# A VectorE sum of the activation slices handed to GpSimd in the two second matmuls

## What was changed

In both second matmuls, from the seventeenth slice on (n % 72 >= 16), GpSimd makes the fourth sum (`t4 = b21 - t2`) and VectorE only the other three. A new semaphore, `g_pool_summed`, tells ScalarE of it. `sums_done(n)` gives how many sums VectorE and GpSimd have made once slice n is done. In GpSimd's program the last slice's sum of the first layer stands between the sums of the next weights' first and second parts.

```diff
 SLOTS = 6
+
+
+SHARED = 2 * NP
+
+
+def sums_done(n):
+
+    layer, i = divmod(n, HALF1)
+    shared = layer * (HALF1 - SHARED) + max(0, i + 1 - SHARED)
+    return 4 * (n + 1) - shared, shared
...
         x_pool_summed = sem("x_pool_summed")
+        g_pool_summed = sem("g_pool_summed")
...
+            def sum_g(n):
+
+                _, _, b21, _, _, t2, t4 = g_quarters(n)
+                pool.wait_ge(g_summed, sums_done(n)[0])
+                nc.gpsimd.tensor_tensor(t4, b21, t2, ALU.subtract).then_inc(g_pool_summed, 1)
+
...
             for p in range(NP):
                 sum_w(1, p)
+            for n in range(SHARED, HALF1 - 1):
+                sum_g(n)
             sum_w(2, 0)
+            sum_g(HALF1 - 1)
             sum_w(2, 1)
...
             for p in range(NP):
                 sum_w(3, p)
+            for n in range(HALF1 + SHARED, N1):
+                sum_g(n)
...
             def round_g(n):
-                act.wait_ge(g_summed, 4 * (n + 1))
+                by_vector, by_pool = sums_done(n)
+                act.wait_ge(g_summed, by_vector)
+                if n % HALF1 >= SHARED:
+                    act.wait_ge(g_pool_summed, by_pool)
                 nc.scalar.activation(g_hi[slot(n)][:], g_raw[slot(n)][:], ACT.Copy).then_inc(g_rounded, 1)
...
             def sum_g(n):
 
-                before = 4 * n
+                before = sums_done(n - 1)[0] if n else 0
...
                 nc.vector.tensor_tensor(t2, b22, b12, ALU.subtract).then_inc(g_summed, 1)
-                dve.wait_ge(g_summed, before + 3)
-                nc.vector.tensor_tensor(t4, b21, t2, ALU.subtract).then_inc(g_summed, 1)
+                if n % HALF1 < SHARED:
+                    dve.wait_ge(g_summed, before + 3)
+                    nc.vector.tensor_tensor(t4, b21, t2, ALU.subtract).then_inc(g_summed, 1)
```

## The program it belongs to

```python
def _moe_ref(x, w_in, w_out):          # first layer
    h = x @ w_in                       # (4608, 512) @ (512, 2048)
    g = h * (1.0 / (1.0 + np.exp(-h)))
    return g @ w_out                   # (4608, 2048) @ (2048, 512)

def _moe2_ref(x, w_in, w_out):         # second layer
    h = x @ w_in
    g = h * np.clip(h + 3.0, 0.0, 6.0) / 6.0
    return g @ w_out

def reference(**kwargs):
    ...
    x = attention(q, k, v)             # (4608, 512)
    x = _moe_ref(x=x, **moe_kwargs)
    return _moe2_ref(x=x, **moe2_kwargs)
```

## Where the time went without the edit

| what | value |
|---|---|
| time, median of 3 runs | 1654.12 us (1651.66 to 1654.45) |
| the profiled execution's own time | 1651.09 us |
| its span in the trace | 1649.3 us |
| TensorE matmul, busy | 1618.1 us (98%) |
| VectorE, busy | 1299.6 us (79%) |
| ScalarE, busy | 739.2 us (45%) |
| GpSimd, busy | 379.6 us (23%) |
| chain that ended last, by engine | TensorE 87%, VectorE 7%, GpSimd 3%, DMA 1%, ScalarE 1% |

### Its profile

The page is one execution under the profiler, slowest core; times in us unless marked ns, Lnnn a source line. Parts: engine busy times, 40 slices in busy tenths (PEclk is TensorE's granted clock), DMA queues, the critical chain, the costliest instruction groups (busy, mean ns, idle before and its releaser), DMA issues.

```text
span 1649.3 us, 33470 instructions
## 1 busy us (share of the span) xinstructions
PE 1618.1 (98%) x13970; PEld 1588.6 (96%) x13970; DVE 1299.6 (79%) x1981; ACT 739.2 (45%) x956; POOL 379.6 (23%) x495
## 2 busy tenths in 40 slices
PE   8799999999999999999999999999999999999998
PEld 8799999999999899999999999999999899999998
DVE  7786777677677898888888877777777899988896
ACT  4454444344334555555555434444444434433342
POOL 5866544442004300000003611111116200000000
PEclk9899999999999999999999999999999999999999
DMA  9446554565245433333335433333335433333431
GB/s 231 125 152 190 179 170 138 175 180 156 106 157 191 167 129 129 128 129 128 128 128 181 152 128 129 128 128 133 137 140 206 155 126 133 133 134 136 140 133 65
DMA packets 140311, 240.58 MB, mean 146 GB/s; under 512 B 49537, under 2 KB 75137, under 8 KB 140161
## 3 DMA queue, kind: packets, MB, share of 16 engines
q1 hardware_dynamic: 90416, 222.33, 39.1%
q10 hardware_dynamic: 49744, 16.13, 3.9%
HBM read 134.61 MB, written 103.81 MB: 145 GB/s over the span
## 4 chain that ended last, share of the span: by engine, by line
PE 87%; DVE 7%; POOL 3%; DMA 1%; ACT 1%; issue 0%; SPq 0%; DVEq 0%
PE acc L677 4%; PE acc L679 4%; PE acc L678 4%; PE zw L677 4%; PE zw L678 4%; PE zw L679 4%; PE xy L677 4%; PE zw L755 4%; PE zw L756 4%; PE zw L757 4%; PE acc L755 4%; PE acc L756 4%; PE acc L757 4%; PE att L677 3%; PE att L678 3%; PE att L679 3%
## 5 line engine op out<-in xcount | busy, mean ns | idle before, releaser
L1084 ACT ACTIVATE g_hi<-g_raw 128x1792 fp32r<-128x1792 f32 x144 | 244.1, 1695 | 151.5 <-DVE g_raw L1355 151.4
L1365 DVE TENSOR_TENSOR g_lo<-g_raw,g_hi 128x1792 fp32r<-128x1792 f32 x144 | 291.3, 2024 | 3.6 <-ACT g_hi L1084 3.5
L579 POOL TENSOR_TENSOR w_raw<-w_raw 128x256 f32<-128x256 f32 x32 | 32.2, 1007 | 508.0 <-DMA w_raw<-in_moe_w_in_dram 327.3
L1078 ACT ACTIVATE g_raw<-g_raw 128x1024 f32<-128x1024 f32 x72 | 76.1, 1058 | 106.5 <-DMA g_raw<-hidden 106.4
L607 POOL TENSOR_TENSOR kv_stage<-kv_stage 72x256 f32<-72x256 f32 x104 | 87.0, 836 | 134.0 <-DMA kv_stage<-in_v_dram 82.6
L1331 DVE SCALAR_TENSOR_TENSOR h_buf<-h_relu,h_buf 128x1024 f32<-128x1024 f32 x56 | 73.5, 1313 | 51.2 <-ACT h_relu L1105 49.9
L1105 ACT ACTIVATE h_relu<-h_buf,half 128x1024 f32<-128x1024 f32 x56 | 64.5, 1152 | 83.3 <-DVE h_buf L1323 83.2
L1349 DVE TENSOR_TENSOR g_raw<-g_raw 128x256 f32<-128x256 f32 x144 | 63.0, 438 | 49.1 <-ACT g_raw L1078 34.1
L1323 DVE TENSOR_TENSOR h_buf<-zw,u 128x512 f32<-128x512 f32 x72 | 49.5, 689 | 61.8 <-PE zw L679 61.7
L677 PE MATMUL xy<-xr_hi,w_hi 128*128 128x256 f32 x288 | 92.4, 321 | 1.6 <-DVE h_buf L1323 1.4
L677 PE MATMUL att<-xr_hi,w_hi 128*128 128x256 f32 x288 | 82.0, 285 | 2.5 <-DVE w_lo L1455 1.4
(11 more groups left out here) (247 smaller groups left out, 6514.8 us busy)
## 6 DMA issues: line engine op xcount, KB each, us to landing
hidden<-h_buf SPq DMA_DIRECT2D x144, 512.0 KB, 2.9
g_raw<-hidden SPq DMA_DIRECT2D x144, 512.0 KB, 3.3
first_layer_t<-y_out SPq DMA_DIRECT2D x18, 512.0 KB, 4.6
x_raw<-first_layer_t SPq DMA_DIRECT2D x9, 1024.0 KB, 6.1
out_dram<-y_out SPq DMA_DIRECT2D x18, 512.0 KB, 4.7
w_raw<-in_moe_w_in_dram SPq DMA_DIRECT2D x16, 512.0 KB, 6.2
w_raw<-in_moe_w_out_dram SPq DMA_DIRECT2D x16, 512.0 KB, 5.7
kv_stage<-in_v_dram SPq DMA_DIRECT2D x56, 144.0 KB
```

Source lines behind the costliest of these rows:

```text
L1078: nc.scalar.activation(h, h, ACT.Silu).then_inc(g_active, 1)
L1084: nc.scalar.activation(g_hi[slot(n)][:], g_raw[slot(n)][:], ACT.Copy).then_inc(g_rounded, 1)
L1365: nc.vector.tensor_tensor(g_lo[slot(n)][:], g_raw[slot(n)][:], g_hi[slot(n)][:].bitcast(fp32), ALU.subtract)\
```

## Expected

The prediction took TensorE as the bound where the change acts; 48 us less VectorE work was worth 0, and the seam between the layers added 0 to +2 us, giving 1654.6 us, range 1651.2 to 1658.2.

## Measured

The edit hardly moved the run time (+0.34%).

The kernel became slower. Its median went from 1652.84 us (13 runs, 1650.43 to 1654.45) to 1658.23 us (13 runs, 1656.35 to 1660.29), both timed side by side: a ratio of 1.0034, 95% interval [1.0026, 1.0042], or +5.4 us. The profiled execution of after took 1659.61 us (span 1657.8 us), at the long end of its runs, and that of before 1651.09 us (span 1649.3 us), so the two traces lie 8.5 us apart where the medians lie 5.4 us apart.

A forecast was written before the change was run, and what follows sets the result against it.

The forecast's parts named there:

- TensorE as the bound: From the seventeenth slice on, TensorE was said to be busy for all of 40 us in a stretch of 40, with 335 matmuls.
- the steady part worth nothing: Away from the seam, VectorE's saving was given a worth of 0 and GpSimd's latency hidden behind the next slice's load.
- VectorE's 48 us less: In both second matmuls, 112 moved sums at 0.425 us were to take 48 us of busy time from VectorE.
- the seam between the layers: Where the first layer's last slice meets the next weights: last split 3 to 4 us later, just in time, costing 0 to +2 us.
- The way to the other side: Late split and VectorE work queued behind it delay the next layer's first chunks 3 to 5 us: about 1658 us, chance 0.17.

## Looking back

### Why the prediction was wrong

The prediction was no change, 1654.6 us with a range up to 1658.2 us; the kernel took 1658.23 us, against 1652.84 us before: +5.4 us, ratio 1.0034 [1.0026, 1.0042]. The forecast stood on 1654.12 us, the median of the first three runs of the kernel before, so its range had room for a cost of 4.1 us.

**The main cause.** The last slice of the first layer's second matmul reaches TensorE too late, because GpSimd makes its fourth sum between the sums of the next layer's first and second weight parts, and ScalarE rounds the second weight part ahead of the slice. The split of the slice into its high and low parts starts at 900.95 us, in place of 893.55; TensorE stands still for 3.2 us, and its clock falls behind that. With only the fourth sums of the first layer's last two slices on GpSimd the kernel took 1657.83 us, 1.0032 [1.002, 1.0044] of before, the whole cost of the change. With all but the last slice's sum on GpSimd it took 1653.02 us, 1.0004 [0.9995, 1.0013], and with all of them there but the last one behind both weight parts 1653.92 us, 1.0007 [0.9998, 1.0016].

**TensorE as the bound, and the steady part worth nothing: right as far as was measured.** From the seventeenth slice on the prediction gave both the saving on VectorE and the latency on GpSimd a worth of zero. TensorE has 336 matmuls in 40 us after, 335 before, and with the second layer's 56 sums alone on GpSimd the kernel took 1651.98 us, 1.0000 [0.9991, 1.0008].

**VectorE's 48 us less: too large, and without effect.** Its busy time fell by 22.9 us. The prediction let GpSimd's sum grow to 2.5 us where it meets a split of VectorE, but left the split at 2.02 us; on average the 144 splits took 2.11 us. GpSimd's sum and VectorE's split start together, and one of them pays. Four lines of the kernel after, GpSimd and VectorE for one slice and then for the next:

```profile
871.11 0.74 POOL L616 TENSOR_TENSOR g_raw<-g_raw 128x256 f32<-128x256 f32 x1 [3.98 <-DVE g_raw L1378]
...
875.06 2.45 POOL L616 TENSOR_TENSOR g_raw<-g_raw 128x256 f32<-128x256 f32 x1 [3.21 <-DVE g_raw L1378]
...
871.27 2.46 DVE L1391 TENSOR_TENSOR g_lo<-g_raw,g_hi 128x1792 fp32r<-128x1792 f32 x1 [0.24 <-ACT g_hi L1109]
...
874.90 2.02 DVE L1391 TENSOR_TENSOR g_lo<-g_raw,g_hi 128x1792 fp32r<-128x1792 f32 x1
```

At 871 us GpSimd starts first and takes 0.74 us, and the split takes 2.46; at 875 us the split starts first and takes its 2.02 us, and the sum takes 2.45. The Trainium skill, on the page SBUF — State Buffer, section Who interferes with whom, says that a VectorE instruction with two inputs in SBUF contends with a GpSimd instruction that reads SBUF, and that "Issue order, not op shape, decides who blocks." This trace agrees: the later of the two is the long one, with 2.46 and 2.45 us.

**The seam named, but its term mis-sized: this is the step that failed.** The prediction put the seam between the layers at 0 to +2 us; it cost 5.4 us. It saw that the last slice's sum stands ahead of the second weight sums and that ScalarE rounds those first, and put the last split 3 to 4 us later, to end near 899 us, just ahead of TensorE at 900.6 us. It moved by 7.4 us and ended at 903.0, and TensorE was ready for it at 899.7 us. The two parts were there in the timeline of before. First, the slice before the last also has its sum on GpSimd, ahead of the first weight part: that part's rounding starts 2.2 us later, and the last slice is activated and summed behind it. Second, the second weight part was summed from 883.9 us on, while ScalarE and VectorE worked on the last two slices; now its four sums can only start at 891.0 us, and two of the four meet VectorE's splits and take 2.52 and 2.40 us, so that they end at 897.6 us. The whole cost needs both sums: with the last slice's sum alone on GpSimd, and not that of the slice before, TensorE's wait was 2.0 us and the kernel took 1654.58 us, 1.0011 [1.0002, 1.002]; with all but the last slice's it took 1653.02 us.

**The clock was not in the sum.** In the window from 892 to 912 us the kernel after lost 50 matmuls, 6.0 us, of which 3.2 us are the wait. The other 2.8 us are a granted clock of 0.50 for some 6 us behind it. With the last two slices' sums alone on GpSimd it was 1.7 us. The size holds beyond the one profiled execution. One less the mean granted clock of an execution, times its span, is an estimate of the time that it lost to the clock; it averages 9.6 us over the 13 executions of the kernel after and 6.7 us over 33 of the kernel before, 2.9 us apart. The Trainium skill has the two levels on the page TensorE: Matmul & The Clock Gate, Part 1 (half rate after idle, full rate when busy); this trace agrees, with a matmul every 0.21 us at a granted clock of 0.50 and every 0.12 us at 1.00.

**The way to the other side: the right late split, but another loss behind it.** The strongest case against the forecast began with this late split and gave about 1658 us, with a chance of 0.17 for slower. But it had the loss arise in the work queued behind the split on VectorE, which was to hold up the next layer's first chunks by 3 to 5 us. In the trace of after TensorE lost its time at the last slice itself and to the clock, and it has no other wait up to 930 us, though VectorE came to the next layer's sums 7.4 us later than before. That its price of 1658 us was met is therefore in part luck. The forecast called a fit "just" that had 1.6 us to spare on an estimate of 3 to 4 us that had not been added up from rows; the delay came out at about twice that, and the chance of 0.17 was too low for it.

**Open.** The profiled execution of after lies 8.5 us over that of before. 6.0 us of it are the seam, and 1.4 us are 12 matmuls lost between 950 and 1000 us at a clock of 0.97, behind a wait for a weight part of 1.8 us. The kernel before has this wait too, but of 1.4 us and with the clock at 1.00. The kernel with all but the last slice's sum on GpSimd has the longer wait and the fall; the same windows of before and of that kernel, in this order:

```profile
940.00:960.00 20.00, 18.59 (x155) 18.39 (x154) 13.70 (x22) 6.12 (x12) 2.26 (x2) 1.00 0.44 158
```

```profile
940.00:960.00 20.00, 18.21 (x140) 18.01 (x139) 13.26 (x21) 4.26 (x10) 1.33 (x2) 0.91 0.44 159
```

The kernel with the last slice's sum behind both weight parts has it as well, and the ones with only the last, only the last two or only the second layer's sums moved don't. But neither does the kernel with all 112 sums in which ScalarE rounds the last slice first. So the many sums of the first layer may cost some 1 to 2 us behind the seam in some executions; the medians (0.5 and 1.5 us over before, both within their intervals) neither show it nor exclude it. The last microsecond was not followed.

### What to carry to other kernels

A sum moved to an idle engine cost nothing measurable here while prepared slices lay ready in front of TensorE, so look for the cost at the seams: there the new instruction stands in the engine's program order between others, and everything behind it waits until its input is there. Ask of each queue what stands behind the moved instruction, who consumes that, and whether an engine rounds or copies in an order that puts it ahead of something urgent; then sum the new chain instruction by instruction, with the durations that they have beside a busy neighbour. And a wait of a few microseconds of TensorE is to be priced with the slow clock that can follow it: 3.2 us of wait were 6.0 us here.

### What the runs showed of the hardware

The clock fell behind waits that were short. With the last slice's sum alone on GpSimd TensorE waited 2.0 us for it, and the windows of that kernel show the clock at 0.57 right behind:

```profile
904.00:908.00 4.00, 4.00 (x21) 4.00 (x22) 3.90 (x6) 2.77 (x4) 0.00 (x0) 0.57 0.02 4
908.00:912.00 4.00, 4.00 (x36) 4.00 (x35) 3.90 (x6) 0.97 (x2) 2.77 (x4) 1.00 0.05 7
```

21 matmuls in 4 us, where there were 36, are 1.8 us lost to the clock behind a wait of 2.0 us. In this execution (1657.23 us, the longest of its runs) wait and clock make 3.8 us, but the kernel's median is only 2.2 us over that of before. The mean clocks fit this: by the estimate above its 11 executions lost 6.9 us on average, 0.2 us more than the kernel before, so the fall doesn't come every time.
